# Router logits of four chunks on the vector engine, with two thirds of the first MLP's split weights streamed from memory

**Profile.** The page is one execution under the profiler, slowest core; times in us unless marked ns, Lnnn a source line. Parts: engine busy times, 40 slices in busy tenths (PEclk is TensorE's granted clock), DMA queues, the critical chain, the costliest instruction groups (busy, mean ns, idle before and its releaser), DMA issues.

```text
span 1002.4 us, 15402 instructions
## 1 busy us (share of the span) xinstructions
PE 980.8 (98%) x6140; PEld 906.0 (90%) x6140; DVE 389.6 (39%) x952; ACT 332.7 (33%) x572; POOL 180.0 (18%) x162
## 2 busy tenths in 40 slices
PE   6899999999999999999999999999999999999996
PEld 6899989989999998998998999889898989898994
DVE  4455331420411320320334566727272644536320
ACT  1332432411511511511423434424243433333320
POOL 3674340100010020020020311110202011111202
PEclk9999999999999999999999999999999999999998
DMA  9986489410020020020018178274635546351403
GB/s 323 363 265 236 162 232 314 140 64 0 1 94 0 0 95 0 0 95 0 1 65 283 66 138 240 57 209 98 187 81 129 144 116 157 106 136 23 115 11 41
DMA packets 74953, 119.89 MB, mean 120 GB/s; under 512 B 12112, under 2 KB 43088, under 8 KB 73744
## 3 DMA queue, kind: packets, MB, share of 16 engines
q1 hardware_dynamic: 58576, 78.62, 25.3%
q0 software_dynamic: 12432, 35.29, 14.7%
q10 hardware_dynamic: 3888, 5.19, 1.4%
HBM read 90.44 MB, written 41.33 MB: 131 GB/s over the span
## 4 chain that ended last, share of the span: by engine, by line
PE 96%; DMA 3%; issue 0%; SPq 0%; POOLq 0%; POOL 0%; ACT 0%
PE bank L519 29%; PE bank L521 29%; PE bank L520 29%; DMA kv_in<-vn 2%; PE bank L581 1%; PE bank L602 1%; PE bank L570 1%; PE bank L532 1%; PE bank L555 1%; DMA result<-y_out,idx 1%; PE bank L594 1%; PE bank L530 1%; PE bank L574 0%; POOLq L86 0%; PE bank L612 0%
## 5 line engine op out<-in xcount | busy, mean ns | idle before, releaser
L519 PE MATMUL bank<-x_hi,w_sb 128*128 128x384 f32 x576 | 194.8, 338 | 0.0
L521 PE MATMUL bank<-x_hi,w_sb 128*128 128x384 f32 x576 | 192.7, 334 | 0.0
L520 PE MATMUL bank<-x_lo,w_sb 128*128 128x384 f32 x576 | 192.6, 334 | 0.0
L1047 DVE TENSOR_TENSOR h_raw<-bank,sig 128x384 f32<-128x384 f32 x64 | 35.7, 558 | 239.6 <-PE bank L521 239.5
L1486 POOL DMA_INDIRECT result<-y_out,idx x40 | 63.6, 1590 | 358.1 <-ACT y_out L948 236.7
L1471 POOL DMA_INDIRECT rows_scratch<-yt,slot_i x36 | 38.6, 1072 | 396.1 <-DVE slot_i L1156 386.9
L520 PEld LDWEIGHTS bank<-x_lo,w_sb 128*128 128x128 f32 x576 | 108.2, 188 | 0.2
L519 PEld LDWEIGHTS bank<-x_hi,w_sb 128*128 128x128 f32 x576 | 108.2, 188 | 0.2
L521 PEld LDWEIGHTS bank<-x_hi,w_sb 128*128 128x128 f32 x576 | 108.1, 188 | 0.0
L519 PE MATMUL bank<-wo_hi,h_hi 128*128 128x512 f32 x216 | 86.5, 400 | 0.0
L519 PE MATMUL bank<-xa_hi,w_hi 128*128 128x384 f32 x256 | 85.8, 335 | 0.0
(11 more groups left out here) (157 smaller groups left out, 1803.4 us busy)
## 6 DMA issues: line engine op xcount, KB each, us to landing
w_in<-w SPq DMA_DIRECT2D x8, 2048.0 KB, 9.1
w_raw<-w SPq DMA_DIRECT2D x32, 512.0 KB, 6.9
rows_scratch<-pads POOLq DMA_DIRECT2D x8, 1290.0 KB, 24.8
xa_in<-rows_scratch SPq DMA_DIRECT2D x32, 192.0 KB, 7.3
result<-zeros POOLq DMA_DIRECT2D x1, 4864.0 KB, 49.8
qk_in<-qT SPq DMA_DIRECT2D x16, 288.0 KB, 5.1
qk_in<-kT SPq DMA_DIRECT2D x16, 288.0 KB, 6.0
kv_in<-kn SPq DMA_DIRECT2D x16, 256.0 KB, 5.8
```

The source lines that it names most:

```text
L519: pe.matmul(o, a_hi, b_hi, start=first, stop=False)
L520: pe.matmul(o, a_hi, b_lo, start=False, stop=False)
L521: return pe.matmul(o, a_lo, b_hi, start=False, stop=last)
L1047: return dve.tensor_tensor(o, a, b, op)
```

**Timings so far.**

| what | before |
|---|---|
| time, median of 3 runs | 1003.84 us |
| the profiled execution: time, span | 1004.29 us, 1002.4 us |
| TensorE busy, share of the span | 980.8 us, 98% |
| VectorE busy, share of the span | 389.6 us, 39% |
| ScalarE, GpSimd busy | 332.7 us, 180.0 us |
| share of TensorE in the chain that ended last | 96% |
| mean DMA traffic | 120 GB/s; 374 GB/s from 140 to 145 us, 0 to 3 GB/s from 215 to 230 us |
| loads of a chunk's x (768 KB), issue to landing | 4.4 to 15.7 us; the longest was the first, issued at 130.2 us |
| pads of one expert (1290 KB), zeros of the result (4864 KB), issue to landing | 24.8 us (median of 8), 49.8 us |
| copy of tile 0 of chunk 2 out of PSUM starts | 296.34 us |
| rest of the next x (`x_lo`, 1.76 us) starts | 301.56 us, after a rounding of 1.48 us |

**Task.**

```python
# attention with decay (no softmax), then a gated MLP, then a mixture of 8 experts, top 2
ret = scores * Dmat                          # 4 x 8 heads, seq 576, head_dim 64
x = (ret @ v)                                # as (2304, 512)
gate = 1.0 / (1.0 + np.exp(-(x @ w_gate)))   # w_gate, w_val: (512, 1536)
x = gate * (x @ w_val) @ w_out               # w_out: (1536, 512)
logits = x @ moe2_w_gate                     # (512, 8)
noise_scale = np.log1p(np.exp(x @ moe2_w_noise))
noisy_logits = logits + noise_scale * noise
# the two largest of 8 per token, softmax of the two, then
out[mask] += top2_w * (np.maximum(x[mask] @ w1[e], 0.0) @ w2[e])
```

**Change tried.** The logits of chunks 1 to 4 are computed by the vector engine: 16 multiply-and-sum instructions a tile, each over 128 x 512 elements, from the finished tile and a copy of the router weights that is broadcast to all partitions (`wr_all`, 32 KB a partition). Tiles 0 and 1 follow `x_rest` at the end of the chunk, tile 2 goes in pieces of 5, 4, 4 and 3 columns before the first products of the next chunk. Chunks 0 and 5 keep the tensor engine's way. The room for `wr_all` is that of four weight blocks: blocks 4 to 11 of the split weights (1 MB each) are stored to memory after the split, and in chunks 2 to 5 all eight are read back through four slots. The pads are written in two parts: three tiles of each expert during attention, from the scalar engine's queue; the other two, and the zeros of the result, after the first scatter.

```diff
+HELD = 4
+RING_W = 4
+STREAMED = FB - HELD
...
+        w_split = nc.dram_tensor("w_split", (STREAMED, P, 4 * KB * P), F32, kind="Internal").ap()
...
+        wa_sb = Region(64 * KIB, 24 * KIB).place("wa_sb", [P, 4, KB, CH], F32R)
+        wa_raw = nc.alloc_sbuf_tensor_at("wa_raw", [P, 4, KB, CH], F32, offset=base + 64 * KIB)
+        wb_sb = Region(88 * KIB, 72 * KIB).place("wb_sb", [P, FB - 3, 4, KB, P], F32R)
+        wb_raw = nc.alloc_sbuf_tensor_at("wb_raw", [P, FB - 3, 4, KB, P], F32, offset=base + 88 * KIB)
+        wr_all = Region(96 * KIB, RING_W * 8 * KIB).place("wr_all", [P, 2, P, KB, E])
...
+            def store_block(f):
+                sp.wait_ge(weight_lo_ready, 2 * f + 2)
+                sp.dma_start(w_split[f - HELD], wb_sb[:, f - 3, :, :, :].bitcast(F32).rearrange("p a k c -> p (a k c)")
+                             ).then_inc(split_stored, 16)
+
+            def stream(f):
+                sp.dma_start(wb_sb[:, FB - RING_W - 3 + f % RING_W, :, :, :].bitcast(F32).rearrange("p a k c -> p (a k c)"),
+                             w_split[f - HELD]).then_inc(streamed[f % RING_W], 16)
...
-            load_weight(1, 0)
+            load_block(3)
             load_unit(6)
-            load_weight(1, 1)
+            load_block(4)
+            load_block(5)
...
-            with sp.Fori(1, NCH) as c:
-                sp.wait_ge(val_ready, FB * c)
-                load_x(c)
+            for f in range(HELD, FB):
+                store_block(f)
+            sp.wait_ge(val_ready, FB)
+            load_x(1)
+            sp.wait_ge(split_stored, 16 * STREAMED)
+            sp.wait_ge(val_ready, FB + HELD + RING_W)
+            for g, r in enumerate((r_gate, r_noise)):
+                sp.dma_start(wr_all[:, g, :, :, :].rearrange("a p k e -> a (p k e)"),
+                             r.rearrange("(a p) k e -> a (p k e)", a=1).to_broadcast([P, P * KB * E])
+                             ).then_inc(wr_all_in, 16)
+            with sp.Fori(0, NCH - 2) as i:
+                for f in range(HELD, HELD + RING_W):
+                    sp.wait_ge(val_ready, FB * i + FB + f + RING_W + 1)
+                    stream(f)
+                load_x(i + 2)
+                for f in range(HELD + RING_W, FB):
+                    sp.wait_ge(val_ready, FB * i + 2 * FB + f - RING_W + 1)
+                    stream(f)
...
+                    home = f + RING_W if streams and HELD <= f < HELD + RING_W else f
+                    if streams and f >= HELD:
+                        pe.wait_ge(streamed[f % RING_W], 32 * turn + 16 * (f // RING_W))
...
-                    if f == 0:
+                    val(f, home)
+                    if not streams and f == 0:
                         turn_y(prev, 2)
-                    if f == 1:
+                    if not streams and f == 1:
                         logits(prev, 2)
-                    if f == 6:
+                    if f == (7 if streams else 6):
                         positions(prev)
...
             def output(c, last=False, first=False):
+                on_pe = first or last
...
-                        if j and f == 3:
+                        if on_pe and j and f == 3:
                             turn_y(c, j - 1)
-                        if j and f == 9:
+                        if on_pe and j and f == 9:
                             logits(c, j - 1)
...
+            def prefill(e):
+                act.dma_start(rows[e * REGION:e * REGION + CH, :].rearrange("(n p) c -> p n c", p=P),
+                              pads.rearrange("p (a c) -> p a c", a=1).to_broadcast([P, TJ, ROW])
+                              ).then_inc(prefilled[e], 16)
...
+                if u >= UNITS - E:
+                    prefill(u - (UNITS - E))
...
+            def logits(c, turn, j, columns, first=False):
+                if 0 in columns:
+                    dve.wait_ge(y_copied, TJ * c + j + 1)
+                for e in columns:
+                    n = 2 * E * j + e
+                    if not first or n >= 2:
+                        dve.wait_ge(logit_step, 2 * E * TJ * turn + n - 1)
+                    spent = (yT[:, :, :].rearrange("p k t -> p (k t)"), bank[6][:, :])[n % 2]
+                    dve.tensor_tensor_reduce(spent.rearrange("p (k i) -> p k i", k=KB),
+                                             yt[:, j, 0:D].rearrange("p (k i) -> p k i", k=KB),
+                                             wr_all[:, e // E, :, :, e % E].rearrange("p i k -> p k i"),
+                                             1.0, 0.0, ALU.mult, ALU.add, lg[:, j, e:e + 1]).then_inc(logit_step, 1)
...
                 if step == 0:
-                    dve.wait_ge(logit_ready, TJ * c + TJ)
-                    link(dve.tensor_copy(lg[:, :, :].rearrange("p j e -> p (j e)"), bank[7][:, 0:TJ * 2 * E]))
+                    if turn is None:
+                        dve.wait_ge(logit_ready, TJ * bool(c) + TJ)
+                        link(dve.tensor_copy(lg[:, :, :].rearrange("p j e -> p (j e)"), bank[7][:, 0:TJ * 2 * E]))
+                    else:
+                        logits(c, turn, TJ - 1, LAST_COLUMNS)
+                        dve.wait_ge(logit_step, 2 * E * TJ * turn + 2 * E * TJ)
+                        at[0] += 1
+                        dve.sem_inc(router_step, 1)
...
+            COLUMNS = (range(0, 5), range(5, 9), range(9, 13))
+            LAST_COLUMNS = range(13, 2 * E)
...
+                later = 2 if turn is None else 3
                 for f in range(FB):
+                    if turn is not None and f < 3:
+                        logits(prev, turn, TJ - 1, COLUMNS[f])
...
-                    if 2 <= f < 8:
-                        router(prev, f - 2, at)
+                    if later <= f < later + 6:
+                        router(prev, f - later, at, turn=turn)
                 h_rest(c, FB - 1)
                 if not last:
                     x_rest(c + 1)
+                    following = 0 if turn is None else turn + 1
+                    if turn is None:
+                        dve.wait_ge(wr_all_in, 32)
+                    logits(c, following, 0, range(2 * E), first=turn is None)
+                    logits(c, following, 1, range(2 * E))
...
             pool.wait_ge(sig_ready, FB)
-            for e in range(E):
-                pool.dma_start(rows[e * REGION:e * REGION + FULL, :].rearrange("(n p) c -> p n c", p=P),
-                               pads.rearrange("p (a c) -> p a c", a=1).to_broadcast([P, TE, ROW])
-                               ).then_inc(prefilled[e], 16)
             pool.memset(zeros[:, :], 0.0).then_inc(zero_set, 1)
             pool.wait_ge(zero_set, 1)
-            pool.dma_start(out.rearrange("(p n) (c d) -> p (n c) d", p=P, d=P),
-                           zeros[:, :].rearrange("p (a d) -> p a d", a=1).to_broadcast([P, OUT_ROWS // P * KB, P])
-                           ).then_inc(zeroed, 16)
...
-            with pool.Fori(0, NCH - 1) as c:
+            scatter(0)
+            for e in range(E):
+                pool.dma_start(rows[e * REGION + CH:e * REGION + FULL, :].rearrange("(n p) c -> p n c", p=P),
+                               pads.rearrange("p (a c) -> p a c", a=1).to_broadcast([P, TE - TJ, ROW])
+                               ).then_inc(rest_filled, 16)
+            pool.dma_start(out.rearrange("(p n) (c d) -> p (n c) d", p=P, d=P),
+                           zeros[:, :].rearrange("p (a d) -> p a d", a=1).to_broadcast([P, OUT_ROWS // P * KB, P])
+                           ).then_inc(zeroed, 16)
+            pool.wait_ge(rest_filled, 16 * E)
+            with pool.Fori(1, NCH - 1) as c:
                 scatter(c)
             scatter(NCH - 1)
```

More of the change, by code:

```diff
@@ L145, in program @@
         x_hi, x_lo, x_raw = Region(52 * KIB, 12 * KIB).split("x", [P, KB, CH])
-        w_sb = Region(64 * KIB, 96 * KIB).place("w_sb", [P, 4, 4, KB, CH], F32R)
-        w_raw = nc.alloc_sbuf_tensor_at("w_raw", [P, 4, 4, KB, CH], F32, offset=base + 64 * KIB)
+        wa_sb = Region(64 * KIB, 24 * KIB).place("wa_sb", [P, 4, KB, CH], F32R)
[3 more added lines that the diff above has]
+        wr_all = Region(96 * KIB, RING_W * 8 * KIB).place("wr_all", [P, 2, P, KB, E])
         h_hi, h_lo, h_raw = Region(160 * KIB, 36 * KIB).split("h", [P, FB, CH])
@@ L222, in program @@
         weight_in = [sem(f"weight_in{g}") for g in range(4)]
+        split_stored = sem("split_stored")
+        streamed = [sem(f"streamed{i}") for i in range(RING_W)]
+        wr_all_in = sem("wr_all_in")
+        logit_step = sem("logit_step")
+        rest_filled = sem("rest_filled")
         wo_in = [sem(f"wo_in{i}") for i in range(4)]
@@ L331, in program, with weight @@
         HALF_DMAS = P // Q + 1
+        def weight(t, t_b, f, i):
+            return t[:, i, :, P * f:P * f + P] if f < 3 else t_b[:, f - 3, i, :, :]
         def rows_of(t):
@@ L391, in load_unit, with load_weight, load_block @@
                 sp.dma_start(kv_in[r][P - TAIL:P, 2 * NBLK, :], vt[b, hp]).then_inc(vt_dma[r], 16)
```

(123 more changed lines are left out.)

**After the run.** The edit cost 6.7% of the run time.

The kernel after takes 1071.01 us (median, 1069.84 to 1074.06), the kernel before 1003.74 us beside it: 1.0673 times as long, 95% interval 1.065 to 1.0696. It is slower by 67.3 us.

The account below looks back on a forecast made before the run. The tensor engine was taken to bound the MLP chunks. From 1003.8 us, less 15 for removed work, plus 2 for small misses, 5 for late x and 2 for stores and pads, came 998 us, range 989 to 1035.

Parts of the forecast that it names:

- The failed step: Vector engine, 48 passes a chunk: each pass takes the 0.60 us pitch of plain products over 512 elements.
- The sum around it: Chunk transitions: first product done at 34.9 us, wanted at 35.3; each further 0.1 us per pass costs 3.7 us.
- rival: Multiply-and-sum with 128-byte weight step: 0.9 us a pass, some 11 us wait per transition, about 1040 us; slower overall 0.37.
- The likeliest case: Whole kernel: passes at 0.60 us just fit before the next chunk's first product; 998 us, faster at chance 0.55.
- Removed work: Tensor engine: one tile's transposes and logits take 0.44 and 0.80 us, so 12 tiles give back about 15 us.
- Late x before chunk 2: Before chunk 2: x queued behind 4 MB of weights and 4 MB of blocks, beside pads and zeros, costs 5 us.
- Stores and pads around attention: Around attention: the added stores and pads cost 2 us.

**Why the prediction was wrong.**

The forecast was 998 us, faster; the kernel became 67.3 us slower, at 1071.01 us.

**The main cause: the multiply-and-sum passes read their weights with a step.** The forecast gave each of the 48 passes a chunk the 0.60 us between two plain products of the same 128x512 size. Those products read both operands in runs of neighbouring numbers; the router weights of one column lie 128 bytes apart. The passes followed each other every 0.95 to 1.04 us. 37 of them stand between the rest of x and the first product of the next chunk, and TensorE waited for that product 14.8 to 15.5 us at the start of each of chunks 3 to 5 and 25.6 us at that of chunk 2: 70.8 us in all. 37 x 0.4 us is 15 us, the steady wait; the other 11 us at chunk 2 go with the late x told of below. With only the layout of the weights changed, so that a column is neighbouring numbers, a pass started every 0.61 us, the steady waits fell to 0.2 to 0.7 us and the kernel took 1010.14 us. With a column in four such runs, which keeps the operand's two-level shape, it took 1008.58 us; with an inner step of 16 bytes the passes were long again and it took 1071.89 us. The failed step is the price of a pass, taken from a row whose operands are laid out otherwise. The sum around it held in the steady chunks: it said that the row of passes just fits at 0.60 us with no reserve, and that each further 0.1 us costs 3.7 us at each transition from one chunk to the next.

The Trainium skill, in "SBUF — State Buffer" (section "Door 1: The DMA port swizzle"), says that SBUF is read in lines of 16 bytes and that at least two accesses to a line are needed for full bandwidth. The runs agree: at a step of 4 bytes a pass took 0.61 us, at 16 bytes and at 128 bytes, one number per line, about 1.0 us. The same passage goes on to call a stride of 4 fp32 numbers free; that is the 16-byte step, and the measurement decides against it.

**The cause was named as a rival, and sized too low.** The prediction said that the 128-byte step might make a pass 0.9 us long, with waits of some 11 us and about 1040 us. The passes took about 1.0 us, x came later than forecast at chunk 2, and the clock came on top. The likeliest case left the step out, and the range ended at 1035 us, below the time that the rival itself gave.

**Removed work: right.** Without the transposes and logits of 12 tiles TensorE was to need 15 us less. Output tiles came 8.16 us apart instead of 9.5, and with packed weights the first tiles of steady chunks followed each other in 75.4 to 75.9 us instead of 79.1: 3.2 to 3.7 us a chunk, 13 to 15 in four.

**Late x before chunk 2: right in kind, mis-sized.** 5 us were set down. x took 20.9 us to land, and even with short passes TensorE then waited 12.4 us and lost 2.6 us more at the lower clock behind the wait. So 998 us would have been missed with short passes too. With short passes and x issued ahead of four weight blocks of 1 MB, x took 16.2 us and the wait was 7.8 us; the kernel went from 1010.14 to 1002.32 us, under 2 us below the kernel before. On how the remaining lateness arises the Trainium skill ("DMA: Bandwidth & Descriptors", section "Queues, rings and completion order") says that a DMA engine takes turns between the queues that have work, a packet at a time. x at the head of its queue, still late beside pads and zeros from another one, agrees with it; no run here took the pads away.

**Stores and pads around attention: about right.** 2 us were set down; the first tile of chunk 1 was 2.9 us later than before. What part the stores and the pads each have in it was not taken apart.

**Left out: the clock.** Behind each long wait TensorE resumed at a lower granted clock (0.58 on average in the ten microseconds around one restart, 1.00 before the wait), and its matmuls started 0.32 us apart instead of 0.17. By these rows the four restarts cost 1.6 to 2.1 us each, about 7 in all; 6.9 us are what the waits and the removed work leave unexplained over the four transitions.

**What to carry to other kernels.**

Price a vector instruction from a row with the same step in its operands, not only the same shape: here one operand with a step of 16 or 128 bytes made a pass 1.6 times as long. Broadcast weights that are reread many times can be put in order once, before they are loaded, so let each instruction read neighbouring numbers; here that alone took the kernel from 1071.01 to 1010.14 us. And when a row of work on an idle engine just fits in front of something that the busiest engine waits for, ask of every input of that row (here x, behind 8 MB issued on its own queue in the 17 us before) when it lands.

**What the runs showed of the hardware.**

- A step of 16 bytes in one fp32 operand of this multiply-and-sum cost as much as one of 128: 0.98 to 1.00 us a pass at 16 bytes, 0.95 to 1.04 at 128, 0.61 at 4.
- A multiply with a sum over 512 numbers costs hardly more than a plain product, 0.61 against 0.60 us; the read of the sum, 0.07 to 0.17 us long in the trace, lies beside the next pass.
- The passes with a step of 128 bytes were slower while TensorE was busy. From 334 to 344 us of the kernel after, with TensorE busy throughout and the DMA share at 0.00, they started 1.04 us apart; from 350 to 362 us, with TensorE idle and the DMA share still 0.00, 0.95 us apart. At a step of 16 bytes the difference was small, 0.99 us against 0.98, and the packed passes started 0.61 us apart in either case. Whether TensorE is the cause, and by what way, was not tried.
- A wait of 15 us cost TensorE more than 15 us: behind it the granted clock was at the lower level, and the first twelve matmuls took 3.95 us where twelve take 2.1 at the full clock.
